# Keys in chunks of 128, seven products of PV per head, five weight chunks split on GpSimd, and q doubled by a transfer

### What does this kernel compute?

```python
batch, n_heads, seq, head_dim = (4, 12, 448, 64)
n_tokens, d_model, d_ff = (1792, 768, 2048)
scores = (1.0 / np.sqrt(64)) * np.matmul(q, k.transpose(0, 1, 3, 2))
scores = cap * np.tanh(scores / cap)                 # cap = 30
attn = np.exp(scores - max(scores))
attn = attn / (np.sum(attn, axis=-1, keepdims=True) + 1e-09)
x = np.matmul(attn, v)        # heads joined: (1792, 768)
h = x @ w_in
g = np.where(h > 0.0, h, np.exp(np.minimum(h, 0.0)) - 1.0)
out = g @ w_out
```

### What was edited?

The keys are cut in chunks of 128, 128, 128 and 64. Scores keep their number of matmuls and fill 128 rows; the keys are padded with zeros to 512, and the last chunk's second 64 rows are not summed. In a fed head the last chunk's 64 keys stand twice in v, rows 0 to 63 and 64 to 127, and the low part of its probabilities is written under the high part, in rows 64 to 127 of prob_hi, so that one matmul does what two did: seven matmuls for eight. The low part of the second half of the chunks is made by two subtractions instead of one. v takes two transfers per head in the first batch and three later, in place of one. In fed heads but the first, the second copy of q (high and low) is a transfer between the halves of SBUF that GpSimd issues, where ScalarE and VectorE wrote it before. GpSimd splits chunks 7, 11, 15, 19 and 3 as well during the first attention, in the fourth buffer of the ring; the first four of them are stored and fetched back before use. GpSimd's loop over the denominators' transfers is laid out by heads, with the transfer of q ahead.

```diff
@@ constants @@
+FULL = S // P
+REST = S - FULL * P
+EARLY = (7, 11, 15, 19)
+SPLIT = list(range(LEAD)) + list(EARLY) + [w for w in range(LEAD, KF + 2 * CO) if w not in EARLY]
@@ tiles @@
-        k_stack = [sb(f"k_stack{i}", [P, S], F32R) for i in range(2)]
-        q_his = [sb(f"q_his{i}", [P, S], F32R) for i in range(2)]
-        q_los = [sb(f"q_los{i}", [P, S], F32R) for i in range(2)]
-        prob_hi = [sb(f"prob_hi{u}", [T, 2, S], F32R) for u in range(2)]
-        prob_lo = [sb(f"prob_lo{u}", [T, 2, S], F32R) for u in range(2)]
-        v_pair = [sb(f"v_pair{i}", [T, NT, 2, D], F32R) for i in range(2)]
+        k_stack = [sb(f"k_stack{i}", [P, NT * P], F32R) for i in range(2)]
+        q_pair = [sb(f"q_pair{i}", [P, 2, S], F32R) for i in range(2)]
+        prob_hi = [sb(f"prob_hi{u}", [P, 2, S], F32R) for u in range(2)]
+        prob_lo = [sb(f"prob_lo{u}", [P, 2 - u, S], F32R) for u in range(2)]
+        v_pair = [sb(f"v_pair{i}", [P, NT, 2, D], F32R) for i in range(2)]
@@ sync: load_v @@
-                sp.dma_start(v_nat[i][:, :, v_cols(i)], v_t[b, s]).then_inc(v_loaded[i], 16)
+                whole, rest = v[b, s, 0:FULL * P, :].rearrange("(c p) d -> p c d", p=P), v[b, s, FULL * P:S, :]
+                sp.dma_start(v_nat[i][:, 0:FULL, v_cols(i)], whole).then_inc(v_loaded[i], 16)
+                sp.dma_start(v_nat[i][0:REST, FULL, v_cols(i)], rest).then_inc(v_loaded[i], 16)
+                if n >= H:
+                    sp.dma_start(v_nat[i][REST:P, FULL, v_cols(i)], rest).then_inc(v_loaded[i], 16)
@@ sync: weights, first feed forward @@
+                    if c + LEAD in EARLY:
+                        fetch_split(0, c + LEAD)
+                    else:
+                        if place(c + LEAD) + RAW < CHUNKS:
+                            load_raw(SPLIT[place(c + LEAD) + RAW])
                         store_split(c + LEAD)
@@ tensor: scores @@
-                        pe.wait_ge(q_hi_ready, n + 1)
+                        pe.wait_ge(q_copied[i], 16 * ((n - H + 1) // 2))
@@ tensor: prob_v @@
-                for j in range(2):
+                for j in range(2 - u):
                     nc.tensor.matmul(o_ps[i][:, 0:S], both[2 * u + j], prob_hi[u][:, j, :],
                                      start=u == 0 and j == 0, stop=False)
                 pe.wait_ge(prob_lo_ready, m - FIRST + 1)
-                for j in range(2):
+                for j in range(2 - u):
                     last = nc.tensor.matmul(o_ps[i][:, 0:S], both[2 * u + j], prob_lo[u][:, j, :],
-                                            start=False, stop=u == 1 and j == 1)
+                                            start=False, stop=False)
+                if u == 1:
+                    last = nc.tensor.matmul(o_ps[i][:, 0:S], both[FULL], prob_hi[1][:, 1, :], start=False, stop=True)
@@ scalar: split_qk, split_weights in the gaps @@
-                if n >= H:
+                if n == H:
                     last = nc.scalar.copy(q_his[i][D:P, :], turned[0:D, 0:S])
-                    if chunk and chunk[0] == 0:
+                    if chunk and chunk[0] == 0 and not by_pool(chunk[1]):
@@ vector: split_qk, low_prob, sum_chunks @@
-                for rows in (slice(0, D), slice(D, P)):
+                for rows in (slice(0, D), slice(D, P)) if n <= H else (slice(0, D),):
-                nc.vector.tensor_sub(prob_lo[u][:, :, :], prob[u][:, :, :],
-                                     prob_hi[u][:, :, :].bitcast(F32)).then_inc(prob_lo_ready, 1)
+                last = nc.vector.tensor_sub(prob_lo[u][:, :, :], prob[u][:, 0:2 - u, :], prob_hi[u][:, 0:2 - u, :].bitcast(F32))
+                if u == 1:
+                    last = nc.vector.tensor_sub(prob_hi[1][REST:P, 1, :], prob[1][0:REST, 1, :],
+                                                prob_hi[1][0:REST, 1, :].bitcast(F32))
+                last.then_inc(prob_lo_ready, 1)
-                    for j in range(2):
+                    for j, rows in enumerate((slice(0, P), slice(0, REST))):
@@ gpsimd @@
+            def copy_q(n):
+
+                pool.wait_ge(q_lo_ready, n + 1)
+                pool.dma_start(q_pair[n % 2][D:P, :, :].bitcast(F32),
+                               q_pair[n % 2][0:D, :, :].bitcast(F32)).then_inc(q_copied[n % 2], 16)
-                if n < LEAD:
-                    round_weights(n)
-                    low_weights(n)
-                    pool.wait_ge(w_lo_ready, n + 1)
+                if n < LEAD or n in (3, 5, 7, 9):
+                    w = SPLIT[n if n < LEAD else (n + 3) // 2]
+                    round_weights(w)
+                    low_weights(w)
+                    pool.wait_ge(w_lo_ready, place(w) + 1)
...
+                if n == H - 2:
+                    round_weights(LEAD)
+                    low_weights(LEAD)
+                    pool.wait_ge(w_lo_ready, place(LEAD) + 1)
             finish(PAIRS - 2)
             for b in range(1, B):
-                for j in range(COMPACT):
-                    p = b * PAIRS + j
-                    store_den(compact_of(p))
-                    load_compact(compact_of(p))
-                    store_compact(compact_of(p))
-                    load_recips(p)
+                for h in range(H):
+                    j = h // 2 - 1
+                    if b * H + h + 1 < TOTAL:
+                        copy_q(b * H + h + 1)
+                    if 0 <= j < COMPACT:
+                        r = compact_of(b * PAIRS + j)
+                        if h % 2 == 0:
+                            store_den(r)
+                            load_compact(r)
+                        else:
+                            store_compact(r)
+                            load_recips(b * PAIRS + j)
```

More of the change, by code:

```diff
@@ L135, in attention_feed_forward @@
         qk_nat = [sb(f"qk_nat{i}", [P, BLK + BLOCKS * D]) for i in range(2)]
-        v_nat = [sb(f"v_nat{i}", [T, NT, P]) for i in range(2)]
-        prob = [sb(f"prob{u}", [T, 2, S]) for u in range(2)]
+        v_nat = [sb(f"v_nat{i}", [P, NT, P]) for i in range(2)]
+        prob = [sb(f"prob{u}", [P, 2, S]) for u in range(2)]
         sums = sb("sums", [P, S])
@@ L150, in attention_feed_forward @@
         tanh_scale = sb("tanh_scale", [P, 1])
+        q_his = [q_pair[i][:, 0, :] for i in range(2)]
+        q_los = [q_pair[i][:, 1, :] for i in range(2)]
         t_ps = pb("t_ps", [P, 512])
@@ L163, in attention_feed_forward @@
         ones_block_ready = sem("ones_block_ready")
-        sums_cleared = sem("sums_cleared")
+        keys_padded = sem("keys_padded")
         ident_zero = sem("ident_zero")
@@ L174, in attention_feed_forward @@
         q_doubled = sem("q_doubled")
+        q_copied = [sem(f"q_copied{i}") for i in range(2)]
         scores_ready = sem("scores_ready")
@@ L229, in prob_of @@
             flat = y_rows[:, :, :, :].rearrange("p t c j -> p (t c j)")
-            return flat[0:T, 2 * u * S:2 * (u + 1) * S].rearrange("p (j s) -> p j s", j=2)
+            return flat[:, 2 * u * S:2 * (u + 1) * S].rearrange("p (j s) -> p j s", j=2)
         def scores_of(m):
@@ L265, in loads_before, with v_count @@
             return 32 * (n // 2 - late) + 16 * QUADS * late
+        def v_count(n):
+            return 16 * (2 * (n // 2 + 1) + (max(n - H, -2) // 2 + 1))
         def keys_of(n, rows):
@@ L286, in store_tile, with place, stores_before, by_pool @@
             return eng.dma_start(out_t[m, r, :, :, c], y_rows[r * BLK:(r + 1) * BLK, :, c, :])
+        def place(w):
+            return SPLIT.index(w)
+        def stores_before(w):
+            return len([x for x in SPLIT[:place(w)] if x % RING == w % RING])
+        def by_pool(w):
+            return place(w) <= LEAD + len(EARLY)
         def w_cols(w):
@@ L292, in w_raw_view @@
         def w_raw_view(w):
-            return w_raw[w % RAW][:, 0:w_cols(w)]
+            return w_raw[place(w) % RAW][:, 0:w_cols(w)]
         def w_half(w, half):
@@ L322, in load_v @@
                     wait(sp, v_ready, n - 1 - H)
-                sp.dma_start(v_nat[i][:, :, v_cols(i)], v_t[b, s]).then_inc(v_loaded[i], 16)
+                whole, rest = v[b, s, 0:FULL * P, :].rearrange("(c p) d -> p c d", p=P), v[b, s, FULL * P:S, :]
[3 more added lines that the diff above has]
+                    sp.dma_start(v_nat[i][REST:P, FULL, v_cols(i)], rest).then_inc(v_loaded[i], 16)
             def load_raw(w):
-                wait(sp, w_lo_ready, w - RAW + 1)
-                buf = w_raw[w % RAW]
+                i = place(w)
+                wait(sp, w_lo_ready, i - RAW + 1)
+                buf = w_raw[i % RAW]
                 if w < KF:
@@ L335, in load_raw @@
                     src = w_out_t[:, h * HALF:(h + 1) * HALF, c * P:(c + 1) * P]
-                sp.dma_start(dst, src).then_inc(w_loaded[w % RAW], 16)
+                sp.dma_start(dst, src).then_inc(w_loaded[i % RAW], 16)
             def store_split(w):
-                sp.wait_ge(w_lo_ready, w + 1)
+                sp.wait_ge(w_lo_ready, place(w) + 1)
```

(72 more changed lines are left out.)

4 lines of the change are left out of this document (1 added, 3 removed).

### What does the profiler show before the change?

The page is one execution under the profiler, slowest core; times in us unless marked ns, Lnnn a source line. Parts: engine busy times, 40 slices in busy tenths (PEclk is TensorE's granted clock), DMA queues, the critical chain, the costliest instruction groups (busy, mean ns, idle before and its releaser), DMA issues.

```text
span 686.5 us, 9367 instructions
## 1 busy us (share of the span) xinstructions
PE 667.3 (97%) x3223; PEld 588.6 (86%) x3223; DVE 545.6 (79%) x876; ACT 473.7 (69%) x653; POOL 65.5 (10%) x99
## 2 busy tenths in 40 slices
PE   7999899999899999999999999999999999999997
PEld 5665798977889899999889999999999999999996
DVE  4898999999999999989899899999999885443000
ACT  6999699998988558888878657888888532331000
POOL 4423100011011000010111000001111100000000
PEclk9999999999999999999999999999999999999999
DMA  6355377787797759889766558889774527887663
GB/s 152 78 153 156 96 260 260 231 278 251 243 290 252 249 188 246 222 218 298 197 201 220 158 168 228 241 230 264 226 217 166 182 93 234 237 268 249 236 209 61
DMA packets 144575, 144.28 MB, mean 210 GB/s; under 512 B 93560, under 2 KB 118544, under 8 KB 138384
## 3 DMA queue, kind: packets, MB, share of 16 engines
q1 hardware_dynamic: 140368, 140.45, 68.2%
q0 software_dynamic: 2304, 2.89, 1.7%
q10 hardware_dynamic: 1856, 0.34, 0.3%
HBM read 112.90 MB, written 30.76 MB: 209 GB/s over the span
## 4 chain that ended last, share of the span: by engine, by line
PE 59%; issue 23%; DMA 9%; DVE 6%; ACT 2%; POOL 1%; SPq 0%; POOLq 0%; DVEq 0%; ACTq 0%
PE acc_ps L498 14%; PE acc_ps L499 14%; PE acc_ps L500 14%; PE o_ps L452 4%; DMA den_rows<-den_sb 4%; DMA recip_rows<-recip_compact 4%; PE s_ps L437 2%; PE s_ps L431 2%; PE o_ps L473 2%; PE o_ps L477 2%; DMA denom<-recip_rows 1%; POOL denom L1082 1%; DVE prob_lo L814 1%; DVE q_los L787 1%; DMA qk_nat<-in_k 1%
## 5 line engine op out<-in xcount | busy, mean ns | idle before, releaser
L498 PE MATMUL acc_ps<-x_hi,w_pair 128*128 128x448 f32 x379 | 139.4, 368 | 1.8 <-DVE e_sb L919 1.8
L498 PE MATMUL acc_ps<-g_hi,w_pair 128*128 128x448 f32 x384 | 140.7, 366 | 0.0
L499 PE MATMUL acc_ps<-g_lo,w_pair 128*128 128x448 f32 x384 | 140.5, 366 | 0.0
L500 PE MATMUL acc_ps<-g_hi,w_pair 128*128 128x448 f32 x384 | 140.2, 365 | 0.0
L499 PE MATMUL acc_ps<-x_lo,w_pair 128*128 128x448 f32 x379 | 138.7, 366 | 0.0
L500 PE MATMUL acc_ps<-x_hi,w_pair 128*128 128x448 f32 x379 | 138.5, 365 | 0.0
L661 ACT ACTIVATE prob<-s_ps,tanh_scale 112x896 f32<-112x896 f32 x78 | 78.3, 1004 | 22.8 <-PE s_ps L437 22.1
L664 ACT ACTIVATE prob<-prob,cap_sb 112x896 f32<-112x896 f32 x84 | 87.8, 1046 | 2.7
L717 ACT ACTIVATE e_sb<-acc_ps 128x448 f32<-128x448 f32 x64 | 34.6, 540 | 76.1 <-PE acc_ps L500 59.0
L814 DVE TENSOR_TENSOR prob_lo<-prob,prob_hi 112x896 fp32r<-112x896 f32 x72 | 78.0, 1084 | 1.6 <-ACT prob_hi L672 1.6
L498 PEld LDWEIGHTS acc_ps<-x_hi,w_pair 128*128 128x128 f32 x379 | 71.2, 188 | 9.3 <-DVE w_pair L939 2.9
(11 more groups left out here) (90 smaller groups left out, 1001.4 us busy)
## 6 DMA issues: line engine op xcount, KB each, us to landing
w_pair<-w_split SPq DMA_DIRECT2D x48, 768.0 KB, 5.5
w_pair<-w_split SPq DMA_DIRECT2D x36, 1024.0 KB, 5.3
w_split<-w_pair SPq DMA_DIRECT2D x16, 768.0 KB, 5.3
w_split<-w_pair SPq DMA_DIRECT2D x12, 1024.0 KB, 7.4
qk_nat<-in_q SPq DMA_DIRECT2D x72, 112.0 KB, 4.7
qk_nat<-in_k SPq DMA_DIRECT2D x70, 112.0 KB, 4.9
w_raw<-in_moe_w_in SPq DMA_DIRECT2D x16, 384.0 KB, 4.0
w_raw<-in_moe_w_out SPq DMA_DIRECT2D x12, 512.0 KB, 4.8
```

The source lines that it names most:

```text
L498: nc.tensor.matmul(acc[:, 0:S], wh, rows_hi(a), start=first and a == 0, stop=False)
L499: nc.tensor.matmul(acc[:, 0:S], wh, rows_lo(a), start=False, stop=False)
L500: last = nc.tensor.matmul(acc[:, 0:S], wl, rows_hi(a), start=False, stop=final and a == blocks[-1])
```

### What were the times without the change?

| What | Value |
|---|---|
| time, 3 runs | 690.65 us median (687.53 to 691.0) |
| profiled execution, its time and its span | 688.34 us, 686.5 us |
| TensorE busy | 667.3 us (97%), 3223 matmuls |
| VectorE busy | 545.6 us (79%) |
| ScalarE busy | 473.7 us (69%) |
| GpSimd busy | 65.5 us (10%) |
| DMA | 144.28 MB, mean 210 GB/s |
| granted TensorE clock | 1.00 in every stretch |
| 30 to 45 us (first attention): PE, DVE, ACT, POOL busy | 15.00, 13.83, 14.69, 7.38 us |
| 75 to 90 us: PE, DVE, ACT, POOL busy | 14.02, 14.46, 10.01, 0.23 us |

### Faster or slower?

The kernel now needs 4.3% more time.

The changed kernel took 721.64 us (median of 4 runs, 713.14 to 723.81) against 690.01 us before: a ratio of 1.0434 with a 95% interval of 1.0356 to 1.0512. It is slower by about 30 us, where 672.5 us had been forecast. The profiled execution is the fastest of the four, 713.14 us, with a span of 711.3 us and a mean granted TensorE clock of 0.977; in the other runs the clock was 0.975 to 0.980 and in the recorded runs of the kernel before 0.994 to 1.000.

What follows compares the result with a forecast made beforehand. TensorE was taken as the limit after the first 75 us, falling behind only in the first feed forward. 690.65 - 13.2 (products) - 5 (waits), with a microsecond left for padding and traffic, gave about 672.5 us, between 666 and 681.

Steps and rivals of the forecast that it cites:

- have about a head of time to land: Fed heads: the 35 transfers of q, 0.23 MB each, were claimed to have about a head of time to land.
- The rival: GpSimd's queue: q transfers behind the denominators', 1 us late in 35 heads, splits costing 5 us; about 717 us; slower 0.03.
- the products: TensorE, PV in 36 fed heads: one product fewer each at 0.367 us, 13.2 us less, all on its path.
- GpSimd's splits: First attention: GpSimd has gaps for five splits; in the way to the other side they hold it up by 5 us.
- The 5 us of vanished waits: First feed forward: VectorE relieved by about 10 us, TensorE by 4.4, so about 5 us of TensorE's waiting vanishes.
- VectorE's savings and additions: VectorE: loses 21.6 us of q_los subtractions and 4.7 us of weight subtractions; split prob_lo gives back about 5.6 us.

### Why was the prediction wrong?

**Main cause.** The kernel became 30 us slower (721.64 against 690.01 us) because q's second copy, now a transfer of 224 KB that can only start when VectorE has written q's low part, lands after TensorE needs it. In the changed kernel's trace TensorE waited 26.0 us in ten waits ahead of the first scores of a head; in the kernel before it waited for nothing there. With the copy given back to ScalarE and VectorE and all else changed, the kernel took 691.0 us instead of 721.64. With the same transfers sent to a tile that nothing reads it took 687.94 us, so it is the wait and not the traffic. With the transfer alone put on the old kernel it took 711.93 us against 688.58.

**The wait costs idle time, and clock behind it.** The traces of the changed kernel and of the one with q doubled by the engines have the same 3187 matmuls. The spans differ by 24.8 us: 12.8 us more idle time of TensorE (711.3 - 675.5 = 35.8 against 686.5 - 663.5 = 23.0) and 12.0 us more busy time. The busy time is for the most part the clock: behind a wait of 4.07 us the granted clock was 0.50 (1.2 of 2.4 GHz) from 158 to 162 us and 0.78 from 162 to 166 us. Over the span it was 0.977 against 0.995, which is 16.4 against 3.4 us of full clock lost. But 2.2 of the 12.0 us lie in the last feed forward, at a granted clock of 1.00 (120.3 against 118.1 us, see the last section). The idle time differs less than the waits for q, since other waits went: those for VectorE's sums were 8.8 us with the engines' q, 5.0 us with the transfer to a spare tile, which relieves VectorE and holds nobody up, and none in the changed kernel. The waits that ended at 197.13 us (3.33 us long) and 331.50 us (5.48 us) have the same beside them, 0.58 from 198 to 202 us and 0.63 from 330 to 334 us; beside those that ended at 316.49 us (0.79 us) and 568.03 us (0.93 us) the clock stayed at 1.00. The Trainium skill, "TensorE: Matmul & The Clock Gate", section "Why this matters for your kernels", advises against long idle gaps of TensorE between bursts of matmuls, since throughput drops behind them; this trace agrees, with the numbers above.

**The step that failed: the transfers of q "have about a head of time to land".** In the nine late heads that the changed kernel's timeline shows (the tenth wait is under 0.4 us), 3.0 to 11.5 us lay between the end of q's low part and TensorE's need, where most heads take 12 to 15 us. VectorE ends that part so late in the head before, and the transfer starts only then. The old kernel's timeline had it: between the end of q's low part and the first scores of its head lay 2.1 us in the closest case.

```profile
155.58 1.25 DVE L787 TENSOR_TENSOR q_los<-t_ps,q_his 64x448 fp32r<-64x448 f32 x2
...
158.94 0.64 PE L431 MATMUL s_ps<-q_his,k_stack 128*112 128x448 f32 x2
```

(155.58 + 1.25 = 156.83 us.) As long as the engines wrote q this slack was enough; a transfer needed 5.2 us in the median from issue to landing, 2.6 at the least and 9.8 at the most, in the changed kernel. The Trainium skill, "DMA: Bandwidth & Descriptors", section "Anatomy of one DMA — SWDGE (gpsimd) path", gives about 2.0 us plus the bytes over 436 GB/s, by which an estimate for 224 KB is 2.5 us; the trace's shortest landing, 2.6 us, agrees; the median, with a DMA share of 0.49 to 0.93 in the stretches of 50 us from 100 to 600 us, was twice that.

**The rival named the mechanism and was given almost no weight.** The prediction's way to the other side said that the transfers of q stand behind those of the denominators in GpSimd's queue, and came to 717 us. In eight of the nine late heads that the timeline shows, the issue came 2.4 to 4.9 us after q was ready, since GpSimd takes its transfers in the program's order and stood in the load ahead, waiting for a store to land (6.29 us in one late head). With the transfer moved ahead of that wait and nothing else changed, the kernel took 698.84 us: 22.8 us are the queue's order. The rest stays with the transfer's own length against the slack, 19.2 us of waits in that kernel's trace. That the rival's 717 us came near 721.64 us is luck: it had 35 heads late by 1 us each, 13.2 us off for the products and 5 us on for GpSimd's splits, where ten heads were late by up to 5.5 us, the products gave nothing that was measured, the splits held nothing up, and the clock, which no term had, came on top. Its chance of 0.03 for slower was much too low: nothing in the profile had been read that ruled it out.

**A second step that failed: the products were priced by their duration.** The prediction took 36 x 0.367 us = 13.2 us off, the mean length of a matmul for what it costs. Matmuls overlap: in the stretch from 400 to 500 us TensorE of the old kernel was busy 100.00 us with 491 of them, 0.204 us each in the mean. Four products more in each fed head of the old kernel cost 0.200 us each in the third feed forward and 19.3 us for all 144, not 52.8 us. So 36 products are worth 7.2 us at the most by that price. The Trainium skill, "TensorE: Matmul & The Clock Gate", section "Step-by-step: what each phase is for", says that a matmul in a stream costs about its columns, and an isolated one more, since the drain of one overlaps the next; by that section's back-to-back gap an estimate for 448 columns is 189 ns, and 200 to 204 ns were measured.

**The 5 us of vanished waits did not come, and the 7.2 us came only in part.** The prediction took off another 5 us for TensorE's waits in the first feed forward. With the chunks of 128 and seven products alone the kernel took 688.6 us against 689.39 us, a ratio of 1.0. In the first feed forward VectorE set the pace (28.53 us busy in 30 us before the change), and a TensorE with less to do waited longer for it: with q doubled by the engines the first feed forward took 173.0 us against 170.6 us, and the clock was 0.97 between 180 and 280 us. In the second and third feed forward that kernel gained 1.9 and 1.4 us. The chunks also add VectorE's small subtraction (the low part of the last 64 keys' probabilities) at a place where TensorE waits for it, 3.0 us in two waits. Giving VectorE more room did not bring the gain either: with its relief of 20 us in full and the transfer sent where nothing waits for it, the kernel took 687.94 us, the first feed forward 2.7 us shorter, the next two 1.6 and 0.9 us longer. Two things stand in its trace there. TensorE waited 2.4 us for the small subtraction before 397.69 us, with a clock of 0.98 between 350 and 400 us; and from 238 to 333 and from 405 to 495 us its matmuls came about 2% slower at full clock, which is an estimate of 3.7 us in 185 us (last section). No run shows what the kernel takes without these.

**What held.** VectorE's savings and additions had the sizes of the sum, 20.8 us of relief together, and GpSimd's five splits fitted into the first attention: the first feed forward's early matmuls began at 77.9 us against 78.5 us. The early split brought nothing by itself: with q doubled by the engines the kernel took 691.0 us with it and 688.6 us without, with intervals that overlap.

### What carries over to other kernels?

Before an engine's write is replaced by a transfer, read from the timeline how long before the reader it ends in the tightest repetition, and compare that with the longest landing in the profile, plus what stands ahead in the issuing queue; a transfer behind another one's completion wait inherits that wait. Price a matmul in a busy stream by the stretch's time over its count, not by its mean duration. A saving on an engine that waits for another within a few per cent of full load is worth little, and waits of some microseconds on TensorE cost clock as well: here 13.0 us more of full clock lost beside 26.0 us of waits.

### What was not expected of the hardware?

That a late transfer costs more than the idle time: 12.8 us more idle time of TensorE came with 12.0 us more busy time for the same 3187 matmuls, most of it with granted clocks of 0.50 to 0.78 in the stretches of 4 us behind or around the longer waits.

In the changed kernel's last feed forward, where nothing waits and the granted clock is 1.00, TensorE was 2% slower than in the others: 120.3 us against 118.0 to 118.1 us in the old kernel and in the experiments. The stretch in the changed kernel, and then one of the same stage with the transfer of q alone:

```profile
600.00:700.00 100.00, 100.00 (x486) 90.81 (x485) 26.22 (x47) 15.06 (x27) 0.00 (x0) 1.00 0.75 228
```

```profile
600.00:700.00 100.00, 100.00 (x495) 92.69 (x494) 26.22 (x47) 15.70 (x28) 0.00 (x0) 1.00 0.75 231
```

The first has 486 matmuls in 100 us and the second 495, with VectorE's busy time equal to the hundredth. This slower pace is not bound to the last feed forward. From 250 to 300 us, at full clock and without a wait, the kernel with the transfer to a spare tile has 244 matmuls, and the one with q doubled by the engines 249:

```profile
250.00:300.00 50.00, 50.00 (x244) 45.41 (x243) 43.87 (x78) 39.48 (x57) 2.84 (x5) 1.00 0.95 255
```

```profile
250.00:300.00 50.00, 50.00 (x249) 46.34 (x248) 47.29 (x84) 40.32 (x59) 1.25 (x2) 1.00 0.83 227
```

In the timelines the start-to-start step of the feed forward's matmuls is 0.203 us at the one pace and 0.207 us at the other, and the pace turns at waits: in the kernel with the spare tile it is the slower one behind the wait that ended at 236.85 us until the one that ended at 334.05 us, and again from 397.69 to 496.74 us; in the changed kernel it is the slower one behind the wait that ended at 568.03 us to the end. What sets the pace no run here shows.
